# Attention, routed experts and an MLP in one kernel: scores per head in row tiles, outputs through ScalarE and GpSimd, squares in the logits stage, MLP loops written out

## The chip, the cores and the metric

One core of a Trainium2 chip runs the whole program. The metric is the device time of one execution in microseconds (us). The core has TensorE (PE in the profile; its weight loads are PEld), VectorE (DVE), ScalarE (ACT), GpSimd (POOL), SyncE (SP) and 16 DMA engines. Each engine runs its own list of instructions in order, and they wait for each other by semaphores.

## What is computed

```
attention, per batch b (4) and head h (8), S = 576 rows, D = 64:
    scores = (q @ k.T) / 8, masked: heads 0 to 3 see the last 32 rows,
             heads 4 to 7 every 4th of the last 128 rows
    attn   = exp(scores - max) / (sum + 1e-9);  out = attn @ v
x = out, heads side by side: 2304 rows of 512
routing: logits = (x/|x|) @ (emb/|emb|).T / tau, 8 experts; the best one and its softmax weight
experts: out[row] = gate * (relu(x[row] @ w1[e]) @ w2[e]),  w1 512 x 1024, w2 1024 x 512
MLP:     h = x @ w_in (512 x 2048);  result = (h * cos(h)) @ w_out (2048 x 512)
```

All inputs and outputs are float32.

## The kernel before

**Attention.** The loop over batches `with ...Fori(0, B) as b` stands on every engine; its body is written out, 12 steps for the four pairs of heads. A step `s` handles two tiles of 96 query rows for both heads of pair `s // 3`. Heads of pairs 0 and 1 use the plain window, those of pairs 2 and 3 the dilated one, whose rows are reordered so that the same band mask fits.

TensorE's order in step `s` is: `scores(b, s)` (L551), the q transposes of the next pair if `s % 3 == 1`, `transpose_probs(b, s - 1)` (L568), `times_v(b, s - 2)` (L576), and the k transposes of the next pair if `s % 3 == 1`. `scores` adds the mask by a bf16 product with the identity (L560, 512 columns) and then makes two float32 products of 128 rows by 256 columns (L564). In them q of both heads lies on the 128 rows, and kT holds head 0 on rows 0 to 63 and head 1 on rows 64 to 127 in two separate column sections with zeros beside them, so one product gives both heads' scores. In the trace a float32 product is two instructions.

VectorE does `shift(b, s)` (L1151: maximum, L1156, and subtraction, L1159, both from PSUM), then `normalise(b, s - 2)` (L1162: denominator L1179, reciprocal L1181, multiply into `osb` L1183, all from the output bank), and if `s % 3 == 1` its half of the k copy (L298, one copy for each head). ScalarE does the q copies (L845), `exps(b, s)` (L852), `probsT_out(b, s - 1)` (L857), its half of the k copy (L850), and in steps 6 to 11 of batches 1 to 3 `squares(b, t)` (L863): the sum of squares of the previous batch's rows out of `xtok`.

PSUM has eight banks: 0 and 1 take q and k transposes, 2 and 3 scores, 4 and 5 transposed probabilities, 6 and 7 outputs, each used in turn.

GpSimd issues the stores of `osb` to `x_rows` after each pair (L492, one for a plain pair, L496, four for a dilated one). SyncE issues all loads in one order: for each pair `p`, q and k of the next pair (L321), at `p == 2` the load of the previous batch's rows into `xtok` (`load_rows`, L344, which waits until all stores of that batch have landed), then V of pair `p` (`load_v`, L324; eight loads if dilated, L342), which waits until `times_v` is through with pair `p - 2`. V of pair 2 is first used by `times_v` of step 6, which TensorE reaches in its step 8.

**Logits and routing.** Twelve groups of two row tiles: eight transposes (L654), copies to `xT` (half on ScalarE L917, half on VectorE L1237), four products with the embeddings (L638, result on 8 rows). The last six squares lie here. GpSimd makes the norms from the squares (L278 to L285), VectorE waits for them (L1254 to L1256), then goes on to the row places, the lane tiles `in_lane` (L1279, four groups) and the row numbers, by which GpSimd gathers rows.

**Experts and MLP.** Float32 products are made from two rounded parts in three passes (L687 to L689). The experts' first six blocks are written out, the rest is a loop. The MLP is a loop over three groups of 768 rows, `with ...Fori(0, NM) as m` on TensorE, ScalarE and VectorE, with 32 units in its body and conditions `If(m > 0)`, `If(m < NM - 1)` and `If(m < 1)` for what the first or last group leaves out.

Of the kernel before, what the change touches and what calls it, by code (L numbers as in the profile page):

```python
# [13 lines left out]
P = 128  # L14
# [7 lines left out]
def fused_kernel(nc, q, k, v, emb, tau, w1, w2, w_in, w_out, out):  # L22
# [30 lines left out]
    SQUARE_STEPS = (6, 7, 8, 9, 10, 11)  # L53
# [12 lines left out]
    with ExitStack() as ctx:  # L66
# [6 lines left out]
        bank = [ctx.enter_context(nc.psum_tensor(f"bank{i}", [P, 512], F32)) for i in range(8)]  # L73
# [35 lines left out]
        mask = sb1("mask", [QT, 2, NT, 2, P], BF16)  # L109
# [17 lines left out]
        sq_junk = sb1("sq_junk", [QT, DM])  # L127
        onehot = sb1("onehot", [QT, RT, E], BF16)
# [14 lines left out]
        kT = [sb2(f"kT{i}", [P, 2, WINDOW + S]) for i in range(2)]  # L143
# [3 lines left out]
        osb = [sb2(f"osb{i}", [QT, NT, 2, D]) for i in range(2)]  # L147
        row_max = sb2("row_max", [QT, 2, 4])
# [49 lines left out]
        denom_done = sem_from("denom_done", 2)  # L198
        inv_done = sem_from("inv_done", 2)
# [12 lines left out]
        ssq_done = sem_from("ssq_done", NT)  # L212
# [57 lines left out]
        def before_this(eng, i, work):  # L270

            with eng.If(i > 0):
                work()
# [13 lines left out]
        def half_out(copy, p, half):  # L287

            for h in range(2):
                rows = slice(h * D, (h + 1) * D)  # L290
                o = kT[p % 2][rows, h, WINDOW:WINDOW + S]
                i = bank[half][rows, 0:3 * QT]
                if p % PAIRS < PAIRS // 2:
                    o = o[:, half * 3 * QT:(half + 1) * 3 * QT]
                else:
                    o = o.rearrange("p (r i) -> p r i", r=DIL)[:, :, half * SEG // 2:(half + 1) * SEG // 2]
                    i = i.rearrange("p (i r) -> p r i", r=DIL)
                last = copy(o, i)  # L298
            last.then_inc(tr_out[half], 1)
# [107 lines left out]
        def _(pool):  # L407
# [75 lines left out]

            with pool.Fori(0, B) as b:
                for p in range(PAIRS):
                    slot = p % 2
# [19 lines left out]
            pool.wait_ge(ssq_done, NT + RT)  # L506
# [27 lines left out]
        def _(pe):  # L534
# [16 lines left out]
            def scores(b, s):  # L551

                p, u = divmod(s, 3)
                if u == 0:
# [4 lines left out]
                o = bank[2 + s % 2]  # L559
                mm(o[:QT, :], ident_bf[:], mask[:, p // 2, 2 * u:2 * u + 2, :, :].rearrange("p t h c -> p (t h c)"),  # L560
                   start=True, stop=False, skip_group_check=True)
                for i in range(2):
                    t = 2 * u + i
                    last = mm(o[:QT, i * 256:(i + 1) * 256].rearrange("p (h c) -> p h c", h=2), qT[p % 2][:, t * QT:(t + 1) * QT],  # L564
                              kT[p % 2][:, :, t * QT:t * QT + KW], start=False, stop=True, skip_group_check=True)
                last.then_inc(s_done, 1)

            def transpose_probs(b, s):  # L568
                pe.wait_ge(exp_done, b * STEPS + (s + 3))
                pe.wait_ge(pt_out, b * STEPS + (s + 3))  # L570
                s %= STEPS
                for i in range(4):
                    last = tp(bank[4 + s % 2][:, i * QT:(i + 1) * QT], probs[s % 2][:, i * KW:(i + 1) * KW], ident[:QT, :QT])  # L573
                last.then_inc(pt_done, 1)

            def times_v(b, s):  # L576
                pe.wait_ge(pt_out, b * STEPS + (s + 5))
                pe.wait_ge(norm_done, b * STEPS + (s + 3))
# [5 lines left out]
                for i in range(4):  # L584
                    last = mm(bank[6 + s % 2][:QT, i * VN:(i + 1) * VN], probsT[s % 2][:, i * QT:(i + 1) * QT],  # L585
                              vw[p % 2][:, 2 * u + i // 2, i % 2, :], start=True, stop=True, skip_group_check=True)
# [9 lines left out]
            def experts():  # L596

                pe.wait_ge(embT_ready, 1)
                pe.wait_ge(norm_done, 6)
# [9 lines left out]
            with pe.Fori(0, B) as b:  # L609
                for s in range(STEPS):  # L610
                    scores(b, s)
                    if s == 4:
                        with pe.If(b < 1):
                            experts()
                    if s == 5:
                        pe.wait_ge(embT_ready, 2)
# [12 lines left out]

# [16 lines left out]
            for G in range(RT // 2):  # L646
                if G == (B - 1) * NT // 2:
# [14 lines left out]
            pe.wait_ge(norm_done, B * STEPS + 4)  # L662
# [150 lines left out]
            with pe.Fori(0, NM) as m:  # L813
                for i in range(2 * FT2):
# [3 lines left out]
                    else:  # L818
                        with pe.If(m > 0):
# [7 lines left out]
        def _(act):  # L827
# [29 lines left out]
            def probsT_out(b, s):  # L857
# [3 lines left out]
                A(probsT[s % 2][:], bank[4 + s % 2][:, 0:4 * QT], ACT.Copy).then_inc(pt_out, 1)  # L861

            def squares(b, t):  # L863

                act.wait_ge(x_in, b * 16)
                t0 = (b - 1) * NT if isinstance(b, int) else within(b - 1, B - 2, "under b > 0") * NT
                act.wait_ge(ssq_done, b * NT + t)
                A(sq_junk[:], xtok[:, bass.ds(t0 + t, 1), :].rearrange("p o c -> p (o c)"), ACT.Square,
                  accum_out=ssq[:, bass.ds(t0 + t, 1)]).then_inc(ssq_done, 1)
# [12 lines left out]
            with act.Fori(0, B) as b:  # L882
                for s in range(STEPS):
# [3 lines left out]
                    if s >= 1:  # L887
                        probsT_out(b, s - 1)
                    else:
                        before_this(act, b, lambda: probsT_out(b, -1))  # L890
                    if s % 3 == 1:
                        next_pair(b, s, k_out)
                    if s in SQUARE_STEPS:
                        before_this(act, b, lambda: squares(b, SQUARE_STEPS.index(s)))
            probsT_out(B, -1)
# [17 lines left out]
            for G in range(RT // 2):  # L913
# [8 lines left out]
                if G >= (B - 1) * NT // 2:  # L922
                    for t in range(2):
# [588 lines left out]
```

## Time and profile before

| | us |
|---|---|
| median of 3 runs | 878.92 (878.09 to 881.27) |
| the profiled execution | 879.44 |
| its span, first to last instruction | 877.5 |

| engine | busy us | share |
|---|---|---|
| TensorE, matmuls | 823.3 | 94% |
| TensorE, weight loads | 745.4 | 85% |
| VectorE | 607.6 | 69% |
| ScalarE | 481.4 | 55% |
| GpSimd | 75.6 | 9% |

Here is the span in 40 equal slices of the page. Each digit is the busy share in tenths (9 is 90% or more), PEclk the clock granted to TensorE in tenths of full speed, DMA the mean busy share of the 16 DMA engines.

```profile
PE   5999999749999999999989999999999999999993
DVE  6888886575555566455567777778777788777762
ACT  3557765315545545444456666676656676656651
PEclk9999999959999999999999999999999999999998
DMA  6498986234444443444242122123212214121001
```

A slice is 22 us. Attention fills the first six and a half, logits and routing reach into the ninth, the experts end in the 21st, the MLP fills the rest. TensorE is busy nearly everywhere but in the routing (slices 8 and 9) and between experts and MLP. Busy shares say which engine has most to do, not what a wait is worth; that is read from the timeline of a stage. In a row of the timeline `[0.73 <-DMA ...]` means that the engine stood idle for 0.73 us before it, until that released it. The recorded end of a matmul is modelled and overlaps the next one, so the work of a group of matmuls is best taken from start to start.

### The profile page before, as it was taken

The page shows a single profiled execution, that of the slowest core. Times are in us where ns is not written, and L with a number is a line of the kernel's source. Part 1 is how long each engine was busy: PE and PEld are TensorE (multiplying, and loading weights), DVE is VectorE, ACT ScalarE, POOL GpSimd, SP SyncE. Part 2 cuts the span into 40 slices and gives each one's busy share as a digit, 9 for nine tenths or more (in the row PEclk, how much of TensorE's full clock was granted, in tenths as well). Part 3 has the DMA queues.
Part 4 walks back from the last instruction along what each step waited for, and adds up shares of the span by engine and source line. Part 5 has one row for each costly group of instructions (what it writes and reads, how often), then busy time and mean ns, then how long its engine had stood idle before and what let it go on. Part 6 is the DMA issues. An engine that isn't in the chain of part 4 may idle for free.

```text
span 877.5 us, 15798 instructions
## 1 busy us (share of the span) xinstructions
PE 823.3 (94%) x4902; PEld 745.4 (85%) x4902; DVE 607.6 (69%) x1169; ACT 481.4 (55%) x919; POOL 75.6 (9%) x134
## 2 busy tenths in 40 slices
PE   5999999749999999999989999999999999999993
PEld 3787876439999999999988999988999988999992
DVE  6888886575555566455567777778777788777762
ACT  3557765315545545444456666676656676656651
POOL 4022112141001000000000000001000002000002
PEclk9999999959999999999999999999999999999998
DMA  6498986234444443444242122123212214121001
GB/s 138 93 221 181 193 198 184 70 109 156 129 165 163 144 129 119 139 144 144 73 145 73 49 73 71 51 63 130 72 49 71 72 48 145 48 72 59 14 0 72
DMA packets 114911, 93.67 MB, mean 107 GB/s; under 512 B 65816, under 2 KB 94488, under 8 KB 114848
## 3 DMA queue, kind: packets, MB, share of 16 engines
q1 hardware_dynamic: 109920, 78.81, 31.1%
q0 software_dynamic: 4928, 14.16, 4.9%
q8 instruction: 23, 0.38, 0.2%
q14 instruction: 40, 0.33, 0.1%
HBM read 83.51 MB, written 9.44 MB: 106 GB/s over the span
## 4 chain that ended last, share of the span: by engine, by line
PE 78%; DVE 7%; DMA 5%; issue 4%; ACT 3%; POOL 1%; DVEq 0%; ACTq 0%; POOLq 0%; SPq 0%
PE bank L687 23%; PE bank L689 23%; PE bank L688 23%; DMA xtok<-x_rows 3%; PE bank L585 2%; PE bank L564 2%; PE bank L638 2%; PE bank L729 1%; PE bank L573 1%; DMA x_rows<-osb 1%; PE bank L654 1%; PE bank L548 1%; ACT yh L1010 1%; DMA dn_raw<-in_moe_w_out_dram 1%; DVE row_max L1156 1%
## 5 line engine op out<-in xcount | busy, mean ns | idle before, releaser
L687 PE MATMUL bank<-yh,up_l 128*128 128x384 f32 x384 | 129.7, 338 | 2.4 <-DVE yl L1409 2.4
L689 PE MATMUL bank<-yh,up_h 128*128 128x384 f32 x384 | 130.1, 339 | 0.0
L688 PE MATMUL bank<-yl,up_h 128*128 128x384 f32 x384 | 129.4, 337 | 0.0
L687 PE MATMUL bank<-dn_h,hid 128*128 128x512 f32 x288 | 113.0, 392 | 4.5 <-DVE hid L1431 4.2
L689 PE MATMUL bank<-dn_h,hid 128*128 128x512 f32 x288 | 113.9, 395 | 0.0
L688 PE MATMUL bank<-dn_l,hid 128*128 128x512 f32 x288 | 113.7, 395 | 0.0
L1219 DVE TENSOR_TENSOR dn_l<-dn_raw,dn_h 128x512 fp32r<-128x512 f32 (+1 forms) x80 | 71.9, 900 | 53.3 <-ACT dn_h L905 53.3
L1025 ACT ACTIVATE work<-bank 128x384 f32<-128x384 f32 x96 | 47.2, 491 | 81.4 <-PE bank L689 78.4
L687 PE MATMUL bank<-xh,up_l 128*128 128x352 f32 x256 | 85.2, 333 | 1.7 <-DVE xl L1351 1.4
L1037 ACT ACTIVATE work<-work 128x384 f32<-128x384 f32 x96 | 50.4, 525 | 66.0 <-DVE work L1426 66.0
L1421 DVE TENSOR_SCALAR work<-work 128x384 f32<-128x384 f32 x96 | 34.5, 360 | 75.3 <-ACT work L1025 75.3
L905 ACT ACTIVATE dn_h<-dn_raw 128x512 fp32r<-128x512 f32 (+1 forms) x80 | 63.7, 798 | 37.6 <-PE bank L689 37.6
L687 PE MATMUL bank<-hid,dn_l 128*128 128x352 f32 x256 | 83.0, 324 | 0.8 <-issue 0.8
L689 PE MATMUL bank<-xh,up_h 128*128 128x352 f32 x256 | 83.6, 326 | 0.0
L688 PE MATMUL bank<-xl,up_h 128*128 128x352 f32 x256 | 83.3, 325 | 0.0
L688 PE MATMUL bank<-hid,dn_h 128*128 128x352 f32 x256 | 83.0, 324 | 0.0
L689 PE MATMUL bank<-hid,dn_h 128*128 128x352 f32 x256 | 82.6, 323 | 0.0
L1219 DVE TENSOR_TENSOR up_l<-up_raw,up_h 128x512 fp32r<-128x512 f32 (+1 forms) x80 | 71.9, 899 | 11.1 <-ACT up_h L905 10.5
L687 PEld LDWEIGHTS bank<-yh,up_l 128*128 128x128 f32 x384 | 72.4, 189 | 6.8 <-DVE yl L1409 2.7
L971 ACT ACTIVATE hid<-bank 128x352 fp32r<-128x352 f32 x64 | 29.7, 464 | 84.9 <-PE bank L689 84.5
L688 PEld LDWEIGHTS bank<-yl,up_h 128*128 128x128 f32 x384 | 72.4, 188 | 4.0
L689 PEld LDWEIGHTS bank<-yh,up_h 128*128 128x128 f32 x384 | 72.3, 188 | 0.0
(194 smaller groups left out, 1659.1 us busy)
## 6 DMA issues: line engine op xcount, KB each, us to landing
up_raw<-in_moe_w_dram SPq DMA_DIRECT2D x32, 512.0 KB, 3.5
dn_raw<-in_moe_w_dram SPq DMA_DIRECT2D x32, 512.0 KB, 3.4
up_raw<-in_moe_w_in_dram SPq DMA_DIRECT2D x24, 512.0 KB, 3.2
dn_raw<-in_moe_w_out_dram SPq DMA_DIRECT2D x24, 512.0 KB, 3.4
qn<-in_q_dram SPq DMA_DIRECT2D x32, 144.0 KB, 2.8
kn<-in_k_dram SPq DMA_DIRECT2D x32, 144.0 KB, 3.3
xtok<-x_rows SPq DMA_DIRECT2D x4, 1152.0 KB, 7.5
x_rows<-osb POOLq DMA_DIRECT2D x8, 288.0 KB, 3.9
```

The source lines that it names most:

```text
L564: last = mm(o[:QT, i * 256:(i + 1) * 256].rearrange("p (h c) -> p h c", h=2), qT[p % 2][:, t * QT:(t + 1) * QT], kT[p % 2][:, :, t * QT:t ...
L585: last = mm(bank[6 + s % 2][:QT, i * VN:(i + 1) * VN], probsT[s % 2][:, i * QT:(i + 1) * QT], vw[p % 2][:, 2 * u + i // 2, i % 2, :], star ...
L638: last = mm(bank[4 + G % 2][:E, 0:2 * QT], embT[:, d, :], xT[G % 2][:, d, :], start=d == 0, stop=d == DT - 1)
L687: mm(o, w[1], x[0], start=first, stop=False, skip_group_check=True)
L688: mm(o, w[0], x[1], start=False, stop=False, skip_group_check=True)
L689: return mm(o, w[0], x[0], start=False, stop=last, skip_group_check=True)
L905: A(hi[s][:, rows, :], raw[s][:, rows, :], ACT.Copy).then_inc(w[f"{which}_hi"], 1)
L971: A(hid[:, f % 4, 0, 0:TB], bank[4 + f % 4][:, 0:TB], ACT.Relu).then_inc(ex_h_hi, 1)
L1025: A(turns, bank[6 + i % 2][:, 0:HR], ACT.Copy, scale=1 / (2 * PI), bias=ROUND).then_inc(turns_ready, 1)
L1037: A(folded, red2, ACT.Abs).then_inc(folded_ready, 1)
L1219: ins = tt(lo[s][:, rows, :], raw[s][:, rows, :], hi[s][:, rows, :], ALU.subtract)
L1421: ts(whole, turns, ROUND, None, ALU.subtract).then_inc(whole_ready, 1)
```

## The change

Attention:

- `kT` loses its separate sections: both heads lie in the same columns, head 0 on rows 0 to 63, head 1 on 64 to 127. The k copies are one copy of 128 rows instead of two of 64. Each step makes two mask products of 256 columns, one for each head's bank, and four score products of 64 rows and 128 columns. The scores of a step take two banks (`score[s % 2][:, h]`, banks 2 to 5), so that transposed probabilities keep bank 6 and outputs bank 7, one each. The mask is stored once, not per head.
- `normalise` on VectorE is split: ScalarE copies the outputs with their denominators to SBUF (`raw`) as soon as `times_v` of step `s - 2` is done, VectorE makes the reciprocal three steps late (`inverse(b, s - 3)`), GpSimd multiplies `raw` by it into `osb`, between its stores.
- ScalarE copies the transposed probabilities within step `s` instead of one step later in its list.
- The embedding transposes (`experts`) move from step 4 of batch 0 to the end of attention.

Logits and routing: all squares stand in the logits stage, tiles 3, 7, 11, ... on VectorE, the other 18 on ScalarE. VectorE's wait for the norms moves behind the third of four lane groups. MLP: the loop over `m` and its conditions become Python loops and conditions on TensorE, ScalarE and VectorE.

```diff
-        bank = [ctx.enter_context(nc.psum_tensor(f"bank{i}", [P, 512], F32)) for i in range(8)]
+        bank = [ctx.enter_context(nc.psum_tensor(f"bank{i}", [P, 512], F32)) for i in range(2)]
+        score = [ctx.enter_context(nc.psum_tensor(f"score{i}", [P, 2, 512], F32)) for i in range(2)]
+        bank += [score[i][:, h, :] for i in range(2) for h in range(2)]
+        bank += [ctx.enter_context(nc.psum_tensor(f"bank{i}", [P, 512], F32)) for i in range(6, 8)]
...
# GpSimd, before the stores of each pair
+                pool.wait_ge(inv_done, b * STEPS + (s + 4))
+                g.tensor_tensor(osb[p % 2][:, 2 * u:2 * u + 2, :, :].rearrange("p t h c -> p h t c"),
+                                raw[s % 2][:, :, 0:D].rearrange("p (h t) c -> p h t c", h=2),
+                                inv[:, s % 2, :].rearrange("p (h t) -> p h t", h=2).unsqueeze(3).broadcast_to([QT, 2, 2, D]),
+                                ALU.mult).then_inc(norm_done, 1)
...
# TensorE
-                mm(o[:QT, :], ident_bf[:], mask[:, p // 2, 2 * u:2 * u + 2, :, :].rearrange("p t h c -> p (t h c)"),
-                   start=True, stop=False, skip_group_check=True)
+                for h in range(2):
+                    mm(score[s % 2][:QT, h, 0:2 * KW], ident_bf[:], mask[:, p // 2, 2 * u:2 * u + 2, :].rearrange("p t c -> p (t c)"),
+                       start=True, stop=False, skip_group_check=True)
                 for i in range(2):
                     t = 2 * u + i
-                    last = mm(o[:QT, i * 256:(i + 1) * 256].rearrange("p (h c) -> p h c", h=2), qT[p % 2][:, t * QT:(t + 1) * QT],
-                              kT[p % 2][:, :, t * QT:t * QT + KW], start=False, stop=True, skip_group_check=True)
+                    for h in range(2):
+                        rows = slice(h * D, (h + 1) * D)
+                        last = mm(score[s % 2][:QT, h, i * KW:(i + 1) * KW], qT[p % 2][rows, t * QT:(t + 1) * QT],
+                                  kT[p % 2][rows, t * QT:t * QT + KW], start=False, stop=True, skip_group_check=True)
...
             def transpose_probs(b, s):
                 pe.wait_ge(exp_done, b * STEPS + (s + 3))
-                pe.wait_ge(pt_out, b * STEPS + (s + 3))
+                pe.wait_ge(pt_out, b * STEPS + (s + 4))
...
             def times_v(b, s):
                 pe.wait_ge(pt_out, b * STEPS + (s + 5))
-                pe.wait_ge(norm_done, b * STEPS + (s + 3))
+                pe.wait_ge(pv_out, b * STEPS + (s + 4))
...
# ScalarE
+            def outputs_raw(b, s):
+                act.wait_ge(pv_done, b * STEPS + (s + 7))
+                act.wait_ge(norm_done, b * STEPS + (s + 3))
+                A(raw[s % 2][:], bank[7][:QT, 0:4 * VN].rearrange("p (a c) -> p a c", a=4)[:, :, 0:D + 1], ACT.Copy).then_inc(pv_out, 1)
...
                     exps(b, s)
-                    if s >= 1:
-                        probsT_out(b, s - 1)
+                    if s >= 2:
+                        outputs_raw(b, s - 2)
...
+                    probsT_out(b, s)
...
# VectorE
+            def inverse(b, s):
...
+                dve.wait_ge(pv_out, G(5))
+                ts(denom[:, s % 2, :], raw[s % 2][:, :, D], 1e-9, None, ALU.add).then_inc(denom_done, 1)
+                dve.wait_ge(denom_done, G(4))
                 V.reciprocal(inv[:, s % 2, :], denom[:, s % 2, :]).then_inc(inv_done, 1)
...
+                if 2 * G + 1 in DVE_SQUARES:
+                    square_sums(2 * G + 1)
...
-            dve.wait_ge(root_ready, 1)
-            link(V.reciprocal(small[:, 2, :], root[:]))
-            tt(lg[:, 2, :, :], lg[:, 0, :, :], over_e(small[:, 2, :]), ALU.mult).then_inc(shifted_ready, 1)
...
+                if t0 == RT - 2 * LANE_TILES:
+                    dve.wait_ge(root_ready, 1)
+                    link(V.reciprocal(small[:, 2, :], root[:]))
+                    tt(lg[:, 2, :, :], lg[:, 0, :, :], over_e(small[:, 2, :]), ALU.mult).then_inc(shifted_ready, 1)
...
-            with dve.Fori(0, NM) as m:
+            for m in range(NM):
```

## Rows read from the trace of the kernel before

**Rows 1.** Busy us by engine (PE PEld DVE ACT POOL), PEclk, DMA, batch 2.

```profile
76.30:107.90 31.60, 30.73 (x254) 25.28 (x252) 28.19 (x68) 21.74 (x52) 5.95 (x11) 1.00 0.87 195
```

**Rows 2.** Timeline, TensorE, one step and transposes; start, duration, engine, line.

```profile
103.52 0.38 PE L560 MATMUL bank<-mask,ident_bf 96*96 96x512 bf16 x1
103.74 1.03 PE L564 MATMUL bank<-kT,qT 128*96 128x256 f32 x4
104.60 0.66 PE L548 MATMUL bank<-ident,qn 96*128 96x96 f32 x6
105.10 0.49 PE L573 MATMUL bank<-ident,probs 96*128 96x96 f32 x4
105.43 0.82 PE L585 MATMUL bank<-vw,probsT 128*96 128x72 f32 x8
106.09 0.66 PE L548 MATMUL bank<-ident,kn 96*128 96x96 f32 x6
```

**Rows 3.** Timeline, VectorE, the first operation of two steps that follow.

```profile
84.14 0.69 DVE L1156 TENSOR_REDUCE row_max<-bank 96x4 f32<-96x512 f32 x1
86.20 0.68 DVE L1156 TENSOR_REDUCE row_max<-bank 96x4 f32<-96x512 f32 x1
```

**Rows 4.** Timeline, a batch's last outputs, their stores, the loads behind them.

```profile
82.25 0.66 PE L548 MATMUL bank<-ident,kn 96*128 96x96 f32 x6
82.85 0.42 DVE L1183 TENSOR_TENSOR osb<-bank,inv 96x256 f32<-96x256 f32 x1
83.98 2.58 POOL L496 DMA_DIRECT2D x_rows<-osb  x4 [5.25 <-DVE osb L1183]
89.25 0.33 SPq L350 DMA_DIRECT2D xtok<-x_rows  x1
90.39 5.93 SPq L342 DMA_DIRECT2D vw<-in_v_dram  x8
100.28 0.82 PE L585 MATMUL bank<-vw,probsT 128*96 128x72 f32 x8
```

**Rows 5.** DMA issues, 95.5 to 96.0 us; last number: us to landing.

```profile
vw<-in_v_dram SPq DMA_DIRECT2D x1, 24.0 KB, 3.9
```

**Rows 6.** Timeline, ScalarE, a copy and the squares.

```profile
80.57 0.47 ACT L861 ACTIVATE probsT<-bank 128x384 f32<-128x384 f32 x1
97.19 0.63 ACT L868 ACTIVATE sq_junk<-xtok 96x512 f32 x1 [0.73 <-DMA xtok<-x_rows]
162.62 0.19 ACT L868 ACTIVATION_READ_ACCUMULATOR sq_junk<-xtok 96x1 f32 x1
```

**Rows 7.** Timeline, TensorE in the logits stage.

```profile
147.89 0.88 PE L654 MATMUL bank<-ident,xtok 96*128 96x96 f32 x8
148.70 1.47 PE L638 MATMUL bank<-xT,embT 128*8 128x192 f32 x8
```

**Rows 8.** Timeline, GpSimd at the start.

```profile
5.09 0.52 POOL L431 TENSOR_SCALAR_AFFINE_SELECT band<-band 96x384 f32<-96x384 f32 x1
```

**Rows 9.** Timeline, VectorE at the start, behind GpSimd's masks.

```profile
8.61 2.78 DVE L1130 CAST mask<-band 96x256 bf16<-96x256 f32 x12
11.32 0.92 DVE L298 COPY kT<-bank 64x288 f32<-64x288 f32 x2
```

**Rows 10.** Timeline, VectorE in the routing.

```profile
173.34 0.35 DVE L1256 TENSOR_TENSOR lg<-lg,small 96x192 f32<-96x192 f32 x1
```

**Rows 11.** Waits in the MLP stage; ScalarE at its second row group.

```profile
PE bank L687 <- DVE hid L1431: 4.2, 7, 1.0
...
591.40 0.49 ACT L1025 ACTIVATE work<-bank 128x384 f32<-128x384 f32 x1 [1.45 <-issue]
```

**Rows 12.** Busy time and clock (after POOL's column) at the MLP's start.

```profile
450.00:452.00 2.00, 0.00 (x0) 0.00 (x0) 1.72 (x2) 2.00 (x4) 0.00 (x0) 1.00 0.57 181
452.00:454.00 2.00, 1.91 (x8) 1.91 (x9) 2.00 (x4) 1.97 (x3) 0.00 (x0) 0.76 0.42 135
454.00:456.00 2.00, 2.00 (x8) 2.00 (x8) 0.91 (x1) 0.53 (x2) 0.00 (x0) 0.50 0.79 232
```

More of the change, by code:

```diff
@@ L52, in fused_kernel @@
     STORES = 16 * 5
-    SQUARE_STEPS = (6, 7, 8, 9, 10, 11)
+    DVE_SQUARES = tuple(range(3, RT, 4))
+    ACT_SQUARES = tuple(t for t in range(RT) if t not in DVE_SQUARES)
     ROW_BANKS = (5, 6, 7, 4)
@@ L147, in fused_kernel @@
         osb = [sb2(f"osb{i}", [QT, NT, 2, D]) for i in range(2)]
+        raw = [sb2(f"raw{i}", [QT, 4, D + 1]) for i in range(2)]
         row_max = sb2("row_max", [QT, 2, 4])
@@ L287, in half_out @@
         def half_out(copy, p, half):
[L289 to L298, printed above, removed]
+            o = kT[p % 2][:, WINDOW:WINDOW + S]
+            i = bank[half][:, 0:3 * QT]
+            if p % PAIRS < PAIRS // 2:
+                o = o[:, half * 3 * QT:(half + 1) * 3 * QT]
+            else:
+                o = o.rearrange("p (r i) -> p r i", r=DIL)[:, :, half * SEG // 2:(half + 1) * SEG // 2]
+                i = i.rearrange("p (i r) -> p r i", r=DIL)
+            last = copy(o, i)
             last.then_inc(tr_out[half], 1)
@@ L628, in _ @@
             times_v(B, -1)
+            experts()
             def logits(G):
@@ L921, in _ @@
                     expert_dn_hi(0, 0)
-                if G >= (B - 1) * NT // 2:
-                    for t in range(2):
-                        squares(B, 2 * G - (B - 1) * NT + t)
+                for t in range(2 * G, 2 * G + 2):
+                    if t in ACT_SQUARES:
+                        squares(t)
             act.wait_ge(shifted_ready, 1)
@@ L1008, in group_hi @@
             def group_hi(m, half):
-                m = m if isinstance(m, int) else within(m, NM - 1, "under m < NM - 1")
                 A(yh[half][:], X[:, :, bass.ds(m * MR + half * HR, HR)], ACT.Copy).then_inc(ml["in_hi"], 1)
@@ L1071, in _ @@
             act.sem_inc(carrier, 1)
-            with act.Fori(0, NM) as m:
+            for m in range(NM):
                 for i in range(2 * FT2):
@@ L1407, in group_lo @@
                 dve.wait_ge(ml["in_hi"], m * 2 + half + 1)
-                m = m if isinstance(m, int) else within(m, NM - 1, "under m < NM - 1")
                 tt(yl[half][:], X[:, :, bass.ds(m * MR + half * HR, HR)], yh[half][:], ALU.subtract).then_inc(ml["in_lo"], 1)
@@ L1461, in _ @@
             dve.sem_inc(carrier, 1)
-            with dve.Fori(0, NM) as m:
+            for m in range(NM):
                 for i in range(2 * FT2):
```

135 lines of the change are left out of this document (66 added, 69 removed).

## The prediction

> **What bounds the kernel now.** I read the busy times by stretch first, then the timeline of one attention step on each engine, then the timeline of SyncE's and GpSimd's queues, and last the waits of the MLP stage. The kernel has four stages: attention to 143 us, logits and routing to 195 us, experts to 449 us, MLP to 866 us. The change leaves the experts alone.
>
> In attention a batch (12 steps, four head pairs) takes 31.6 us [rows 1]. TensorE is busy 97% of it, VectorE 89%. TensorE's own work in a step, start to start, is: mask 0.22, scores 0.86, transposes of the probabilities 0.33, product with V 0.66, and twice in a pair of heads six transposes at 0.50 [rows 2]. A pair of heads (three steps) is thus 3 x 2.07 + 1.0 = 7.2 us of TensorE, while a quarter of the batch is 7.9. VectorE needs 2.06 us for a step without a k copy [rows 3] and 0.9 more for the k copy, so about 7.1 to 7.6 a pair. The two pace each other; neither is alone the bound.
>
> A third chain is nearly as late, and no busy share shows it [rows 4]. Call E the end of a batch's last product with V; it falls in step 1 of the next batch (82.25, where the k transposes start). VectorE writes osb until 83.27, GpSimd issues the last four stores, and SyncE, which waits for all stores of the batch, issues the load of xtok at 89.25, that is E + 7.0. Behind it on the same queue stand the eight loads of V for pair 2, from 90.39 at some 0.76 us each. The last is issued at 95.7 and lands 3.9 us later [rows 5], at E + 17.4. The product that needs it starts at 100.28, E + 18.0 [rows 4]. The slack is 0.6 us, and part of it is there only because ScalarE waits for xtok in its squares (0.73 us in front of the copy of qT) [rows 6].
>
> **The change, part by part.** The sum is made against the profiled execution: 879.4 us, a span of 877.5 and 1.9 around it. It lies 0.5 us above the median of three, 878.92.
>
> *Scores in row tiles.* Columns streamed stay the same: the four products of 128 columns with 64 rows take the place of two of 256 columns with 128. If the two heads overlap in the array, 0.86 falls towards 0.5; each product depends on the one before in its own half, so not below. If they don't overlap it stays 0.86. The eight weight loads are pitched like those of the product with V, eight in 0.66 [rows 2], and I take that as the likely floor. Against it stands the change of shape between neighbours. In the logits stage eight transposes between products of another array shape take 0.81 [rows 7], where eight at the pitch of rows 2 take 0.67, so a switch costs about 0.14; each step now has two. The bounds are 0.55 (overlap, switches free) and 0.86 + 0.28 = 1.14 (no overlap, two switches). I take 0.66 + 0.2 = 0.86, no gain on TensorE. The Trainium skill (TensorEngine Tiling, Key Properties) says that tiles load weights and multiply independently, but that a change of tiling mode drains the engine. By the first alone scores would take 0.55, by both about 0.8; rows 7 agree with the drain, and no run yet shows the overlap.
>
> *VectorE and ScalarE.* VectorE loses the 0.42 us multiply [rows 4], and half of the k copy. A pair falls to about 6 us. ScalarE gains a copy of 260 columns each step, under the 0.47 of its 384-column copy [rows 6], and stays near 1.8 us a step. Banks 6 and 7 are single now, but ScalarE takes the outputs out just behind the exponential, while TensorE transposes, so I price that at nothing (0.1 a step if it isn't hidden). With VectorE off the path a pair goes from 7.85 to 7.2 plus some 0.25 of waits, 7.45: 0.13 us less per step. That holds only where data is there.
>
> *The store chain.* The outputs of a batch's last step are now inverted one step later (lag 3) and multiplied on GpSimd. From E: k transposes 0.5, mask and scores 1.08, semaphore 0.2, the two 0.69 operations of the shift 1.45, the two small ones 0.35, so the inverse is there at E + 3.6. The GpSimd multiply of 256 columns with two inputs isn't in the trace. Its nearest row, 384 columns with one input in 0.52 [rows 8], bounds it by 0.35 and, at twice the rate, 0.70; I take 0.65 and 0.1 for the semaphore, E + 4.35. From osb to the xtok load stays 83.27 to 89.25, 5.98: E + 10.3. V follows 0.6 later, its last issue 5.35 after that, landing 3.9 later: E + 20.2. TensorE would be ready at two pairs plus 1.9, E + 16.8. So TensorE waits 3.4 us in each of batches 1 to 3. The five steps behind it are 12.5 us of TensorE and took 31.6 - 18.0 = 13.6; I take 13.0. A batch becomes 33.2 us, 1.5 to 1.6 more than now although its steps are shorter. Three batches: +4.5.
>
> *The clock.* TensorE's granted clock fell from 2.4 to 1.2 GHz after a stretch of two us without a matmul at 450, and about 3 us passed at the lower level [rows 12], so 1.5 to 1.7 us of work were lost. A wait of 3.4 us is longer. I count 1.6 us in two of the three batches, +3.2 (bounds 0 and 4.8).
>
> *Batch 0 and the start.* No xtok load there: 14 steps x 0.13 = -1.8; the embedding transposes and their wait go, -0.7; the dilated loads of its pair 3 may hold it, +0.3. Sum -2.2. At the start twelve mask copies of 256 columns take 2.78 us [rows 9]; half as wide I take 2.0. The k copy behind them halves from 0.92. Together -1.2, since TensorE waits for that copy.
>
> *Between attention and logits.* TensorE now waits for ScalarE to copy the last outputs (0.2 + 0.45 + 0.1) and does four embedding transposes (0.33): +1.1. The squares, 0.63 and 0.19 for the read of the sum [rows 6], go to the logits stage: ScalarE gets 18, 15 us in the 26 us of the stage, beside twelve copies of about 0.5 and two weight roundings, and a copy's products stand a whole group of 2.2 us behind it; VectorE gets six. I price this at nothing; without that cover it is 1 to 2 us.
>
> *Routing.* The reciprocal and the 0.35 us multiply [rows 10] that wait for the norms move behind three lane groups. That frees up to 0.4 where they stood and adds 0.6 on the way to the row numbers: +0.3 (bounds -0.1 and +0.6).
>
> *MLP written out.* ScalarE's first instruction of a new row group comes 1.45 us after the one before, with nothing waited for, which is the loop's branch; TensorE then waits about 1.0 us, at both boundaries, out of 4.2 us of such waits [rows 11]. Straight code ends that; the rest of these waits is work. -2.1 (bounds 0, if code loading takes its place, and -3).
>
> Sum: 879.4 - 2.2 - 1.2 + 4.5 + 3.2 + 1.1 + 0.3 - 2.1 = 883.0 us.
>
> **The rivals.** *Row tiles cost more than they save* (slower). The heads don't overlap and both switches are paid, 1.11 instead of 0.86. It decides from 0.9 on. Batch 0 has 14 steps, the others count it six times each on the chain above: 32 x 0.25 = 8, so 891 us. For it: rows 7. Against: nothing stands between the two halves of the array.
> *Row tiles overlap freely* (0.6). The same 32 steps give -8, of which batch 0's V loads keep 1.5, and the wait for V stays: 876.5, and 873 if the clock holds.
> *V is not late* (faster). If the stores come out a step's time sooner than I think, or the loads land in 2.5 us, all 50 steps gain 0.13, the three squares waits of about 1 us go, and neither the 4.5 nor the 3.2 is paid: 879.4 - 6.5 - 3 - 0.7 - 1.2 + 1.1 + 0.3 - 2.1 = 867. Against it: a slack of 0.6 us now, and 3.3 us more in front of it.
> *The clock holds, all else as forecast*: 880.
>
> **How the numbers follow.** The forecast with its neighbours, the clock holding in one, two or no batch, has 0.45 (879 to 886); row tiles dearer 0.2; row tiles free 0.2; V in time 0.1; the rest, such as code loading or ScalarE late in the logits stage, 0.05. The likeliest is 883.0 us. The range is 869 to 891. About 0.5%, 4.4 us, is what a measurement of this kernel can tell from no change. Faster by more than that takes V in time and most of the free row tiles, 0.28; slower takes the dear tiles and the upper half of the forecast, 0.37; within it 0.35.
>
> **What would show it.** In the profile after: TensorE idle for about 3 us in front of the product with V of step 6 in batches 1 to 3, ended by a load of V; xtok loads about 10 us behind E, not 7; a batch of 33 us with the clock at 1.2 GHz behind some waits; scores at 0.8 to 0.95 start to start; no idle of 1 us at the MLP's row groups. The prediction is wrong if the V loads land before TensorE is there, if scores fall under 0.7 or over 1.0, or if the multiply on GpSimd takes over a microsecond.

## The result and the profile after

The changed kernel takes 903.17 us, median of six runs (897.98 to 906.97), against 878.5 before: ratio 1.0266, 95% interval 1.024 to 1.0292. It is slower by 24.7 us where 4 were forecast, and outside the range. Later comparisons of this section use the profiled run, 900.35 us with a span of 898.7, against the span of 877.5 before.

The loss is all in attention. The first mask product starts at 12.1 us (12.5 before) and the last product with V ends at 164.6 (142.8 before): +21.8. Then the first gather comes 25.3 us later than before (208.82 against 183.53), the MLP's first product 24.0 later (476.07 against 452.09) and the end of the span 21.2 later: logits and routing add 3.5, the experts give 1.3 back and the MLP 2.8. The page's line of the clock over 40 slices:

```profile
PEclk9999978785999999999999999999999999999998
```

The clock falls in slices 5 to 8, inside attention. Where it falls, the timeline of TensorE shows every operation stretched (start, duration, engine, line):

```profile
23.48 1.17 PE L596 MATMUL score<-kT,qT 64*96 64x128 f32 x7
...
25.26 1.45 PE L617 MATMUL bank<-vw,probsT 128*96 128x72 f32 x8
...
56.49 0.38 PE L590 MATMUL score<-mask,ident_bf 96*96 96x256 bf16 x2
56.80 0.68 PE L596 MATMUL score<-kT,qT 64*96 64x128 f32 x8
57.42 0.71 PE L578 MATMUL bank<-ident,qn 96*128 96x96 f32 x6
...
111.74 1.45 PE L617 MATMUL bank<-vw,probsT 128*96 128x72 f32 x8 [1.74 <-DMA vw<-in_v_dram]
...
113.55 1.17 PE L596 MATMUL score<-kT,qT 64*96 64x128 f32 x8
```

At 56 us the scores take 0.62 start to start, at 113 they take 1.1. The same 1.17 and 1.45 stand at 23 us, although the record of the clock (first change recorded later) gives 1.00 there: the durations tell that the start ran at 1.2 GHz too, until 43.7 us. Before, the long form ends at 16.4 us. Windows of the two later falls (busy by engine as in [rows 1], clock third from the end):

```profile
108.00:112.00 4.00, 2.26 (x22) 1.73 (x23) 2.08 (x5) 2.37 (x6) 1.11 (x2) 0.99 1.28 253
112.00:116.00 4.00, 4.00 (x27) 3.37 (x27) 1.20 (x2) 0.80 (x2) 0.77 (x1) 0.50 0.92 174
116.00:120.00 4.00, 4.00 (x26) 3.37 (x26) 1.99 (x7) 1.08 (x3) 0.61 (x1) 0.50 0.47 107
120.00:124.00 4.00, 4.00 (x36) 3.67 (x36) 1.32 (x4) 2.24 (x6) 0.61 (x1) 0.73 0.53 118
...
148.00:152.00 4.00, 3.40 (x25) 2.79 (x26) 1.38 (x5) 1.21 (x4) 1.38 (x2) 0.68 0.43 93
152.00:160.00 8.00, 8.00 (x51) 6.73 (x50) 3.92 (x11) 3.66 (x8) 1.24 (x3) 0.50 0.90 284
160.00:168.00 8.00, 6.77 (x41) 6.20 (x41) 1.80 (x8) 3.26 (x9) 5.83 (x10) 0.50 0.16 43
168.00:172.00 4.00, 4.00 (x24) 2.07 (x23) 1.94 (x5) 2.36 (x7) 1.13 (x2) 0.76 0.29 74
```

Time at 1.2 GHz is the sum of (1 - clock) x 2 x length: 10.2 us behind the wait at 110, 20.5 us behind the one at 147. Behind the wait at 77 there is none. Eight us hold 51 products at 1.2 GHz and 83 at 2.4 (44 to 52 us), so 0.39 us is lost per us. In attention that is 31.6 at the start, 10.2, and 15.0 of the last one, 57 us, so 22 us lost by this estimate, against 1.5 before (12.5 to 16.4 us). That is nearly the whole loss. The other changes about cancel: TensorE's waits in attention behind the first mask product sum to 11.4 us, against 4.6 before, and a step's own work is some 0.1 us shorter, 48 times. Waits of the whole span (released by, total us, times, longest):

```profile
PE bank L578 <- ACT qT L873: 5.1, 13, 1.5
PE bank L617 <- DMA vw<-in_v_dram: 4.8, 3, 1.7
...
PE score L590 <- ACT kT L878: 2.4, 10, 0.3
...
PE score L715 <- DVE hid L1453: 0.9, 2, 0.5
PE bank L715 <- DVE hid L1453: 0.9, 1, 0.9
```

V is late three times, as forecast, by half as much (1.62, 1.74 and 1.39 us). The copies of Q and K on ScalarE are a wait that was forecast at nothing. The MLP's waits fell from the 4.2 us of [rows 11] to 1.8.

### The profile page after: what moved, and what is told of

It reads as the page before. It is cut to its first block, busy times and chain, and to the rows that moved or that the text cites. A ratio compares the mean times of both kernels' runs of the same rounds, so it can differ in the third digit from the quotient of the medians.

```text
span 898.7 us, 15809 instructions
## 1 busy us (share of the span) xinstructions
PE 841.6 (94%) x5142; PEld 762.2 (85%) x5142; DVE 582.6 (65%) x1117; ACT 485.9 (54%) x939; POOL 105.6 (12%) x182
## 4 chain that ended last, share of the span: by engine, by line
PE 79%; issue 6%; DVE 5%; DMA 2%; POOL 2%; SPq 2%; ACT 1%; POOLq 0%; DVEq 0%; ACTq 0%
PE bank L715 14%; PE bank L717 14%; PE bank L716 14%; PE score L716 9%; PE score L717 9%; PE score L715 9%; PE score L665 2%; PE bank L617 2%; PE score L596 2%; SPq L352 2%; DMA vw<-in_v_dram 1%; POOL osb L506 1%; DVE yl L1431 1%; PE bank L605 1%; DMA x_rows<-osb 1%
## 5 line engine op out<-in xcount | busy, mean ns | idle before, releaser
L557 POOL DMA_INDIRECT out_dram<-osb,id_now x18 | 18.8, 1047 | 567.4 <-ACT osb L1078 552.6
L715 PE MATMUL score<-dn_h,hid 128*128 128x512 f32 x192 | 75.1, 391 | 1.1 <-DVE hid L1453 0.9
L717 PE MATMUL score<-dn_h,hid 128*128 128x512 f32 x192 | 75.8, 395 | 0.0
L716 PE MATMUL score<-dn_l,hid 128*128 128x512 f32 x192 | 75.8, 395 | 0.0
L1460 DVE TENSOR_TENSOR work<-bank,work 128x384 f32<-128x384 f32 x96 | 53.5, 558 | 18.8 <-ACT work L1070 18.8
L936 ACT ACTIVATE up_h<-up_raw 128x512 fp32r<-128x512 f32 (+1 forms) x80 | 63.5, 795 | 2.3 <-issue 2.3
L1070 ACT ACTIVATE work<-work,half_pi 128x384 f32<-128x384 f32 x96 | 59.3, 618 | 3.1
L1186 DVE TENSOR_REDUCE row_max<-score 96x4 f32<-96x512 f32 x48 | 33.0, 687 | 40.6 <-PE score L596 40.5
L1448 DVE SCALAR_TENSOR_TENSOR work<-work 128x384 f32<-128x384 f32 x96 | 53.6, 558 | 3.3
L1445 DVE SCALAR_TENSOR_TENSOR work<-work,bank 128x384 f32<-128x384 f32 x96 | 53.2, 555 | 3.3
```

Source lines behind the costliest of these rows:

```text
L715: mm(o, w[1], x[0], start=first, stop=False, skip_group_check=True)
L716: mm(o, w[0], x[1], start=False, stop=False, skip_group_check=True)
L717: return mm(o, w[0], x[0], start=False, stop=last, skip_group_check=True)
L936: A(hi[s][:, rows, :], raw[s][:, rows, :], ACT.Copy).then_inc(w[f"{which}_hi"], 1)
L1070: A(cosine, folded, ACT.Sin, scale=-1.0, bias=half_pi[:, 0:1]).then_inc(cosine_ready, 1)
L1445: stt(red1, whole, -TWO_PI_HI, h, ALU.mult, ALU.add).then_inc(red1_ready, 1)
```

## The experiments

Theory T1: score products on 64 rows keep TensorE at 1.2 GHz for longer, at the start and after any gap. Rivals: T2, the gaps alone do it; T3, more and smaller products do it. All medians are against the kernel before run beside them (878.6 to 879.6 us).

**The rows undone: e1_full_rows.**

```
-    kT = [P, WINDOW + S];     mm(score.., qT[rows, ..], kT[rows, ..])
+    kT = [P, 2, WINDOW + S];  mm(score.., qT[:, ..], kT[:, h, ..])
```

> Only the row tiles are undone: each head's keys stand again in a section of their own between rows of zeros (two copies of 64 rows for each half of K), and the four score products of a step use all 128 rows; the banks, the order on ScalarE, GpSimd's multiply, the later squares and the MLP stay as in the changed kernel. Theory T1 (the products on 64 rows hold the granted clock at 1.2 GHz, at the start until 43.7 us and for 10 and 19 us after the waits for V): the clock is up by about 16 to 20 us as in the kernel before, the drops after the waits for V last under 5 us, and of the 24.7 us some 18 come back: 883 to 888 us. Rival T2 (the idle time of TensorE, behind V and behind ScalarE, holds it down): nothing of this is undone, 900 to 906 us. Rival T3 (more and smaller products, 128 columns each and two masks a step): also 900 to 906 us.

Measured: 891.19 us, ratio 1.0132 (1.0114 to 1.015); its four runs lie within 1.5 us. 12 us come back, not 18. The start did what T1 said: full clock from about 17.5 us. What T1 said of the waits for V isn't tested here, since at this pace no V is late by more than 0.2 us. This is its window at 20 to 28 us, and a step's mask and scores:

```profile
20.00:28.00 8.00, 7.13 (x73) 6.74 (x70) 6.09 (x14) 4.07 (x11) 0.61 (x1) 1.00 0.35 78
```

```profile
25.41 0.38 PE L592 MATMUL score<-mask,ident_bf 96*96 96x256 bf16 x2
25.63 1.04 PE L597 MATMUL score<-kT,qT 128*96 128x128 f32 x8
```

73 products where the changed kernel has 52, and TensorE is less busy (7.1 of 8 us against 8.0). More idle time and more products, and yet the clock is up: T2 and T3 fall for the start. What ate the rest is the K copy on ScalarE, now two copies of 64 rows: TensorE waits 8.6 us for it in place of 2.4, and a pair takes 8.57 us. At the way out of attention the full-row kernel runs at 1.2 GHz too, for 6.8 us (154 to 161), which the kernel before doesn't.

**V ahead of x_rows: e2_v_first.**

```
+    load_v(b, 2)      # moved ahead
     load_rows(b)      # waits for the stores
```

> SyncE issues the loads of V of the third pair ahead of the load of x_rows that waits for the stores, and nothing else is changed from the changed kernel. The waits of TensorE for V (1.6 to 1.9 us each in three batches, 5 us) go. If a gap in TensorE's work is what lets the clock fall, the drops at 111.7 and 149.4 us go too (some 4 and 7 us of lost work), while the slow start stays: 885 to 890 us. If the clock falls without the gaps, only the waits go: 897 to 899 us. If V's load is late for another reason: 903 us.

Measured: 902.2 us (1.0203 to 1.0278). The gaps moved, they didn't go: now the next Q and K, behind x_rows, are late by 8.7 us in sum, and long stretches at 1.2 GHz begin at 80 and at 120 us. The miss is in my picture of the queue, not of the clock.

**ScalarE's order: e4_act_order, and with full rows: e6_full_order.**

```
-    q_out(s); exps(s); outputs_raw(s-2); probsT_out(s); k_out(s)
+    exps(s); outputs_raw(s-2); q_out(s+1) or k_out(s); probsT_out(s)
```

> ScalarE copies Q and K out ahead of the transposed probabilities of the step, which wait for TensorE; nothing else is changed from the changed kernel. TensorE's waits for the Q copy (0.22 to 0.38 us a pair) and the K copy should go, 0.3 to 0.6 us in each of 24 pairs: 889 to 896 us, with the clock as it was in the changed kernel. If these waits are covered by the chain through VectorE and the exponentials: 903 us. If the missing idle time is also what lets the clock rise (T2): the half clock at the start ends before 30 us and the time is under 888 us.

> The changed kernel with its score products on all 128 rows and with ScalarE's copies of Q and K ahead of the transposed probabilities: both edits of e1_full_rows and e4_act_order. The pair falls from the 8.57 us of e1 to about 7.7 to 7.9 us (the Q copy's 4.3 us and the K copies' 0.6 us a pair go), so that TensorE reaches V before its last load has landed, as in e4. T1 (row tiles hold the clock down): waits for V appear, and the half clock behind each lasts under 5 us, against 9 to 19 us in the changed kernel and about 10 us in e4; 881 to 886 us. If it is the gap alone that costs the long stretches of half clock: 10 us behind each here too, 890 us or more.

Measured: e4 902.08 us (1.0232 to 1.031), e6 886.71 (1.0057 to 1.0111). The two differ by the rows alone (with the copies of K that go with them) and have the same kind of gap in the same three places. One of each, e4 first, with the windows behind it:

```profile
73.84 1.53 PE L617 MATMUL bank<-vw,probsT 128*96 128x72 f32 x8 [4.29 <-DMA vw<-in_v_dram]
...
76.00:80.00 4.00, 4.00 (x28) 3.37 (x28) 1.63 (x4) 1.49 (x3) 0.61 (x1) 0.50 0.33 75
80.00:84.00 4.00, 4.00 (x29) 3.72 (x26) 1.63 (x4) 2.21 (x5) 0.61 (x1) 0.50 0.73 160
84.00:88.00 4.00, 3.73 (x42) 3.00 (x41) 2.77 (x6) 1.80 (x4) 0.61 (x1) 0.98 0.44 99
```

```profile
71.17 0.90 PE L618 MATMUL bank<-vw,probsT 128*96 128x72 f32 x8 [3.15 <-DMA vw<-in_v_dram]
...
72.00:76.00 4.00, 4.00 (x27) 3.99 (x26) 1.62 (x4) 1.77 (x4) 0.54 (x1) 0.58 0.66 154
76.00:80.00 4.00, 4.00 (x45) 4.00 (x44) 2.54 (x6) 2.69 (x7) 0.68 (x2) 1.00 0.64 143
```

Behind each of its three gaps (3.15, 2.40, 2.01 us) e6 has 3.4 us at 1.2 GHz; behind each of its own (4.29, 2.95, 2.69) e4 has 10.2. A gap starts it in both; the edit of the rows decides how long it lasts. e4's expected gain didn't show for this reason: at 2.4 GHz its pair did fall from 7.83 to 7.25 us, but it met V earlier and waited 11.5 us for it.

**The heads apart: e5_rows_apart.**

```
-    for i in range(2): for h in range(2):
+    for h in range(2): for i in range(2):
```

> The row tiles stay, but the two products of one head stand next to each other, so that of the four products of a step only the middle two can run at once on different rows. T1 as it stands (a product on 64 rows is what holds the clock down, together or apart): the clock rises late again and the scores of a step take 0.1 to 0.2 us more, 903 to 910 us. If it is the two heads running at once that holds it down: the clock is up early and the time is 885 to 895 us.

Measured: 901.4 us (1.023 to 1.0316). The clock is up at 32 us, then come 17.1 us at 1.2 GHz behind a wait for V of 2.57 us and 3.4 behind one of 1.79: late and long again, so it isn't the two heads running at once that counts. The scores take 0.62 as before, not 0.1 to 0.2 more, so side-by-side heads aren't what makes them cheap either.

**x_rows one pair later: e8_late, and with the order: e7_order_late.**

```
-    if p == 2: load_rows(b)
+    if p == 3: load_rows(b)
```

> The changed kernel with the load of x_rows one pair later on SyncE's queue, and ScalarE's order as in the changed kernel. Pairs stay at 7.8 us, so that there is room for every load: no wait for V or Q and K, and no half clock after the start: 903 less 5.3 us of waits and some 11 us of half clock, 883 to 889 us. If row tiles let the clock fall without a gap as well: half clock in the middle of the attention with no wait ahead of it, 893 us or more.

> The changed kernel with ScalarE's copies of Q and K ahead of the transposed probabilities, and with the load of x_rows one pair later on SyncE's queue (behind the loads of V of the third pair and of the next Q and K, ahead of V of the fourth). If the waits for V come from the load's place, and the half clock later than the start from those waits, both go and the pairs run at the 7.25 us that e4 shows at full clock; the late rise at the start stays. 11.5 us of waits and about three times 4 us of half clock come off e4's 902 us: 876 to 882 us. If SyncE's queue itself is the limit at that pace (8 loads of V take it 6 us and the four of Q and K 2 us, beside 7.25 us): waits and drops stay, 890 us or more.

Measured: e8 898.48 us (1.0168 to 1.0286), e7 899.56 (889.8 to 904.73; 1.0106 to 1.0235). Both expectations missed in the same way: now V of the fourth pair, right behind x_rows, is late (e8: 2.03 and 3.57 us). e8 then shows its longest stretch, 20.5 us, with TensorE busy throughout:

```profile
84.00:92.00 8.00, 8.00 (x51) 6.80 (x50) 3.25 (x8) 2.55 (x8) 2.93 (x6) 0.50 0.68 153
```

e8 also shows how much the start varies. In batch 0 its instructions are those of the changed kernel, yet by 32.6 us its scores are short while the changed kernel's are long (changed kernel first):

```profile
32.59 1.17 PE L596 MATMUL score<-kT,qT 64*96 64x128 f32 x8
...
32.55 0.68 PE L596 MATMUL score<-kT,qT 64*96 64x128 f32 x8
```

In the profiled runs with row tiles and no work ahead of the scores the start ends at 25.8 us (e14, below), 29 to 33 (e2, e4, e5, e7, e8), 42.5 (e10, below) or 43.7 (the changed kernel); with full rows at about 16 to 18.

**Four buffers of V: e10_v4, and with full rows: e12_full_v4.**

```
-    vw, v_in: 2;  wait_ge(pv_done, b * STEPS + 3 * p + 3)
+    vw, v_in: 4;  wait_ge(pv_done, b * STEPS + 3 * p + 1)
```

> e7_order_late with four buffers of V in place of two, so that SyncE may issue V of a pair two steps earlier. TensorE's 12 us of waits for V in e7 go, and with them what sets off the half clock (some 10, 23 and 8 us of it, near 17 us of work lost); the late rise at the start stays. Theory T1 (row tiles hold the clock down at the start and after a gap; without a gap they leave it up): 870 to 876 us, no half clock between 35 us and the end of the attention. If row tiles let the clock fall without a gap: 885 us or more, with half clock in the middle. If SyncE's queue is too slow for pairs of 7.25 us even so: Q, K or V late, 880 us or more.

> e10_v4 with the score products on all 128 rows: the pair e10 and e12 differs in the rows alone (and in the copies of K that go with them), and neither has a wait for V. T1: the clock is up before 20 us here and about 30 us in e10, and then stays up in both, so that each shows its own pace: 7.25 us a pair in e10, about 7.8 us here. 16 pairs make 9 us, the start gives 5 to 7 us back: 873 to 878 us, 2 to 4 us more than e10.

Measured: e10 878.5 us (874.72 to 882.8; ratio 0.9966 to 1.0009), e12 875.2 (874.17 to 875.67; 0.9933 to 0.9967). Most of the 24.7 us is back in e10, and e12 is 0.5% faster than the kernel before. The pace of each, from a wait that returns once a pair, e10 first:

```profile
89.71 0.55 PE L605 MATMUL bank<-ident,probs 96*128 96x96 f32 x4 [0.28 <-ACT probs L883]
96.96 0.55 PE L605 MATMUL bank<-ident,probs 96*128 96x96 f32 x4 [0.28 <-ACT probs L883]
```

```profile
91.69 0.55 PE L606 MATMUL bank<-ident,probs 96*128 96x96 f32 x4 [0.15 <-ACT probs L884]
99.31 0.54 PE L606 MATMUL bank<-ident,probs 96*128 96x96 f32 x4 [0.15 <-ACT probs L884]
```

7.25 us a pair against 7.62: row tiles save 0.37, six us over 16 pairs, once nothing waits. e10 loses more than that at the start (1.2 GHz to about 43 us in the profiled run, the slowest of its ten) and behind one V wait of 2.4 us. Behind that wait stand only 3.4 us at 1.2 GHz, in spite of the row tiles (8 us at a mean clock of 0.79):

```profile
112.00:120.00 8.00, 7.94 (x70) 6.68 (x72) 3.57 (x9) 3.83 (x10) 3.49 (x6) 0.79 0.91 199
```

I had expected the reverse order of the two; "about 30 us" for the start was wrong.

**Work ahead of the first scores: e11_v4_warm, and in the changed kernel: e15_warm.**

```
+    for _ in range(n): mm(bank[7][:, 0:P], ident[:], ident[:], ...)   # n = 3, then 5
```

> e10_v4 with eight more products of 128 rows by 128 columns on the unit matrix, three in the idle time of TensorE between the transposes of the first Q and K (1.4 us) and five in that ahead of the first scores (2.2 us); their sums are not used. If idle time ahead of the scores is part of why the clock rises late under row tiles: up before 20 us instead of about 30, 5 to 6 us less than e10. If products on 64 rows alone decide: the same as e10 within 1 us.

> The changed kernel with the eight products on the unit matrix ahead of the first scores, and nothing else. Its clock was at half until 43.7 us. If the start is a cost of its own, that is 9 to 12 us less than the changed kernel: 891 to 894 us. If a kernel that is ahead only meets more waits for V and more half clock behind them, the gain is eaten up: 898 to 903 us.

Measured: e11 879.94 us (872.18 to 880.54), e15 900.91 (1.0218 to 1.0259). In both the clock is up before the first scores. In e11 it stays up to a V wait of 3.8 us at 69; 20.5 us at 1.2 GHz follow, and the gain is gone in this run and in the median (the fastest of its eight took 872.18). In e15 it is lost at once:

```profile
16.95 0.77 PE L578 MATMUL bank<-ident,kn 96*128 96x96 f32 x6 [0.96 <-ACT qT L879]
...
16.00:20.00 4.00, 3.05 (x22) 2.51 (x23) 2.10 (x7) 1.63 (x5) 0.00 (x0) 0.72 0.22 50
20.00:28.00 8.00, 8.00 (x51) 6.73 (x51) 3.77 (x9) 3.08 (x7) 0.61 (x1) 0.50 0.25 54
```

Waits of up to 0.96 us for ScalarE, and then 24 us at 1.2 GHz with TensorE never idle. The windows also confirm what the durations alone said of the changed kernel's start: same counts, and here the record has the 0.50.

**x_rows behind all of V: e13_best, e14_best_cold, e16_full_best.**

```
-    load_rows(b); load_v(b, 3)
+    load_v(b, 3); load_rows(b)      # e13, with the eight products; e14 without; e16 full rows
```

> e11_v4_warm with the load of x_rows behind all V of its batch on SyncE's queue, not ahead of V of the fourth pair, where its 1152 KB delayed V (issued by 68.5 us, landed at 73.4 us in e11, a wait of 3.8 us and 20 us of half clock behind it). If that wait is what sets off the half clock, nothing is left of either: from e11's 879 to 880 us the wait of 3.8 us and some 8 to 10 us of lost work go, 865 to 869 us, the clock up from 16 us to the end of the attention and 7.25 us a pair. If row tiles let the clock fall without a wait: half clock in the middle of the attention, 873 us or more.

> e13_best without the eight products ahead of the first scores. Only the start differs: clock up at 30 to 44 us as in e7 and e10 in place of 16 us, so 7 to 12 us more than e13: 873 to 880 us, and more spread between its runs than e13 or the kernel before has. If the eight products aren't what raised the clock in e11: the same as e13.

> e13_best with the score products on all 128 rows: e13 and e16 differ in the rows alone, with the clock up early and no wait for V in either. Each shows its own pace, 7.25 us a pair in e13 and 7.63 us here (e12), so 16 pairs make 6 us: 871 to 875 us here. If e13 is slower than this, row tiles cost clock even in unbroken work.

Measured: e13 879.3 us (0.9978 to 1.0035), e14 881.86 (1.0011 to 1.006), e16 882.6 (1.0018 to 1.0042). All missed. In each trace no V is late any more, but the Q of the next batch is; e13 and e16 first:

```profile
77.99 1.22 PE L578 MATMUL bank<-ident,qn 96*128 96x96 f32 x6 [4.47 <-DMA kn<-in_k_dram]
```

```profile
79.55 0.71 PE L580 MATMUL bank<-ident,qn 96*128 96x96 f32 x6 [1.25 <-DMA kn<-in_k_dram]
...
113.97 0.71 PE L580 MATMUL bank<-ident,qn 96*128 96x96 f32 x6 [3.67 <-DMA kn<-in_k_dram]
```

Behind the 4.47 us e13 has 17 us at 1.2 GHz, and behind a wait of 1.70 us for the same load e14 has 13.6; behind 3.67 us e16 has 3.4, behind 1.25 none. In the second half of each batch SyncE issues sixteen loads of V (12 us), eight of Q and K (4 us) and x_rows (1152 KB) in the time of two pairs, 14.5 or 15.2 us. Wherever x_rows stands, what is behind it is nearly late; e12's place is the one that held at its pace. Whether row tiles reach e13's 865 us with no late load at all, no run shows.

**The MLP alone: b1_mlp_out.** The kernel before, `Fori` and `If` of the MLP replaced by Python's `for` and `if`.

> The kernel before with the MLP's loop and branches written out, and nothing else of the change. The profile after showed the end of the span 21.2 us late where the gather was 25.3 us late, that is 3 to 4 us gained behind the gather: 874.5 to 876 us if these are the loop's, 878 to 879 us if they come from elsewhere (the experts' stage, the clock).

Measured: 876.43 us, ratio 0.9979 (0.9961 to 0.9997), 2.2 us less (0.3 to 3.4 by the interval).

**The way out of attention: e17_early, e18_early_warm.** In e12, 5.6 us lie between the end of the last product with V and the first product of the logits (behind their sixteen transposes), where the kernel before has 1.6. Its timeline, several engines:

```profile
137.37 2.56 POOL L527 DMA_DIRECT2D x_rows<-osb  x4 [0.71 <-POOL osb L508]
...
139.89 1.25 POOL L508 TENSOR_TENSOR osb<-raw,inv 96x256 f32<-96x256 f32 x2
140.66 0.38 ACT L895 ACTIVATE raw<-bank 96x260 f32<-96x260 f32 x1 [2.60 <-POOL osb L508]
141.19 0.56 PE L634 MATMUL bank<-ident,emb_sq 8*128 8x8 f32 x4 [2.12 <-ACT raw L895]
```

The multiply stands behind four store issues on GpSimd, ScalarE's copy behind the multiply, TensorE behind the copy.

```
-    raw, inv, denom: 2 buffers;  times_v(-1); experts() in bank[7]
+    raw, inv, denom: 3 buffers;  experts() in bank[2]; times_v(-1)
```

> e12_full_v4 with the way out of attention freed: three buffers for the raw outputs and their inverses, so that ScalarE's copy does not wait for GpSimd's multiply behind the stores (2.6 us there), and the embedding transposes in a bank of the scores, ahead of the last product with V. In e12 5.6 us lie between the last product with V and the first of the logits, in the kernel before 1.6. If that term (forecast at +1.1, +4.0 in e12) is this queue, about 3 us come off e12's 875.2: 872 to 873.5 us. If the logits stage is held by something else (the squares, the clock): 875 us.

> e17_early with the eight products ahead of the first scores. With full rows the clock is up by 20 us anyway: 0 to 1.5 us less than e17. If being ahead by so little makes a load of V, Q or K late (as in e16): up to 5 us more than e17.

Measured: e17 872.59 us, ratio 0.9915 (0.9885 to 0.9945), 2.6 us less than e12; e18 872.33 (0.9878 to 0.9946). Both beat the kernel before and the changed one. In e17 TensorE's wait is gone and 3.0 us are left in place of 5.6:

```profile
137.76 0.97 PE L618 MATMUL bank<-vw,probsT 128*96 128x72 f32 x8 [0.23 <-ACT raw L895]
138.52 1.49 PE L684 MATMUL bank<-ident,xtok 96*128 96x96 f32 x8
...
140.00:144.00 4.00, 3.75 (x17) 1.92 (x15) 1.85 (x4) 2.22 (x7) 2.82 (x6) 0.50 0.19 50
```

The 1.49 and the window's 0.50 show a second part: TensorE stands at 1.2 GHz for 6.8 us here, in e12 as well as in e17, and in e17 no wait ahead of it is longer than 0.81 us. The kernel before keeps 2.4 GHz at this place. Why is open; no run takes this one away (e18 has 3.4 us of it).

## Why the prediction was wrong

**The clock is the step that failed.** It read [rows 12], where about 3 us passed at 1.2 GHz, and carried them over: 1.6 us of work a drop, 3.2 in sum, 4.8 at most. That row stands in the MLP, where every product has 128 rows. With full rows it holds here too (e6: 3.4 us behind each gap). With 64-row scores the changed kernel has 10.2 and 20.5 us behind two of its three waits for V (that it would be two of three was right), and the start, for which I had no term at all, lasts to 43.7 us and not 16.4 (25.8 to 42.5 in the other traces with row tiles and no added work). Together some 21 us in the profiled run, in place of 3.2. No rival had it; all three of mine that touched the clock asked only whether it falls.

**Scores.** I took 0.86 and no gain. Measured at 2.4 GHz: scores 0.62, the mask ahead of them 0.09 more, the transposes behind 0.06 more. That sums to 0.77, and e10 against e12 gives 0.12 a step: between my forecast and the rival at 0.6. The 0.09 isn't the mask's second product: with full rows both mask products take 0.22 (e1), as the one did before. So a small price stands at each change of array shape, 0.15 a step in sum, where [rows 7] had made me expect 0.28 and take 0.2. The Trainium skill (TensorEngine Tiling, Key Properties) says such a change drains the engine; the 0.09 and the 0.06 fit it. Its other half, tiles working in parallel, isn't needed for the 0.62, since e5 has it with the heads apart.

**ScalarE's order, priced at nothing.** The copy of Q stands behind the copy of the transposed probabilities, which waits for TensorE. That costs 0.22 to 0.30 us twice a pair and kept the pair at 7.8, the 7.45 of the forecast not reached. With the order mended it is 7.25. The reasoning had looked at the engine's busy time and not at what its queue waits for.

**The store chain and V.** The mechanism was right and the places too. The multiply took 0.61 (0.65 forecast). With E at 59.42:

```profile
68.67 0.33 SPq L360 DMA_DIRECT2D xtok<-x_rows  x1
69.24 5.93 SPq L352 DMA_DIRECT2D vw<-in_v_dram  x8
```

x_rows went out at E + 9.3 (forecast 10.3), V was there at 78.76, E + 19.3 (forecast 20.2), and TensorE was ready at E + 17.7, not 16.8, because its pairs were hardly shorter. So 1.4 to 1.7 us three times, not 3.4. The sum had read 0.6 between x_rows and the first V, where its own rows have 1.14 (89.25 and 90.39); it gave no reason for that, and 0.57 was measured.

**Out of attention.** +1.1 forecast. The changed kernel has about 4.0 us where 1.6 were, some +2.4, all at 1.2 GHz; e12 has +4.0. The sum had ScalarE's copy but not the multiply behind GpSimd's stores that the copy waits for. e17 takes that wait away and gets 2.6 us back. Nor had it the clock: the sixteen transposes take 2.75 us in e12 and took 1.63 before. The squares were priced at nothing, rightly: at 2.4 GHz the groups of the logits follow each other every 2.2 us, as before.

**MLP.** -2.1 forecast, -2.2 by b1. The clearest term of the sum, read from one row with nothing else near it [rows 11]. Routing was forecast at +0.3: from the transposes of the logits to the first gather the kernel before takes 13.97 us (169.56 to 183.53) and the changed one 14.43 (194.39 to 208.82), +0.5. The start was forecast at -1.2 and measured -0.4 (12.48 to 12.09): the mask copies fell to 1.71 us, but the copy ahead of them rose from 0.73 to 1.72.

The range missed since its clock bound came from the same row as the value. A bound has to ask what differs between the place of the row and the place of the term.

## What to carry to other kernels

Before you halve the rows of TensorE's products to save time, price the clock with a run, not with a row from full-row work: here 0.37 us a pair, six in all, could be won, and 21 us were lost. If row tiles are used, every gap counts, so mend late loads and engine order first; and a late load that is moved in a full queue makes the next one late.

## What was not expected of the hardware

With score products on 64 rows (0.6 of each 2.4 us step) TensorE mostly stayed at 1.2 GHz for long after a gap, though it was then busy without a pause. The traces with row tiles have 21 such stretches that begin behind a wait inside attention: 19 of 10.2 to 24 us and two of 3.4 (e5 behind 1.79 us, e10 behind 2.37). With 128 rows, otherwise alike, there are four, all of 3.4 us (three in e6, one in e16). Every edit that takes the 64 rows away also takes away the changes of array shape between neighbours, so which of the two it is, nobody has shown here; nor why two stretches were short.

The length of the gap doesn't tell whether the clock falls. Inside attention all waits for a load of 1.7 us or more had a fall behind them, but so had one of 1.39 (the changed kernel), while waits of 1.62 (the changed kernel), 1.64 (e15) and 1.44 (e7) had none; gaps of about 1 us sufficed once (e15). The Trainium skill (TensorE: Matmul & The Clock Gate, HAM oscillation) describes waits for a DMA as what lets the clock fall. The traces agree on that much: inside attention all falls but e15's first stand behind a late load. Those at the way out do not.

The times spread more with row tiles: 6 to 15 us between the runs of one kernel (9 us in the changed one), but 2.7 in e15; with full rows 1.5 to 3.9. That the clock makes this spread is likely, not shown.

A 64-row product of 128 columns is issued every 0.155 us at 2.4 GHz (four in 0.62), a 128-row one every 0.22 (four in 0.87, e1). The 0.62 stands also when the two heads' products don't alternate (e5). Why is open.
